# Pairs of attention levels side by side on TensorE, the odd one from copies that ScalarE makes

## The chip, the cores and the metric

One core of a Trainium2 chip runs the whole program. The time is the device time of one execution in microseconds (us). The kernel before is given by the median of 3 executions and by one profiled execution.

## The reference

A gated linear attention (B = 4, H = 8, S = 768, D = 48), whose output is the input of two expert layers, all in float32:

```
for t in range(S):
    cur = einsum('bhd,bhe->bhde', u * k_t, v_t)
    y_t = einsum('bhd,bhde->bhe', r_t, state + cur)
    state = w_t[..., None] * state + einsum('bhd,bhe->bhde', k_t, v_t)
x  = y as (B*S, H*D) = (3072, 384)
x2 = (sigmoid(x @ w_gate) * (x @ w_val)) @ w_out        # 384 -> 1536 -> 384
h2 = x2 @ w2_in                                         # 384 -> 2048
out = where(h2 > 0, h2, exp(min(h2, 0)) - 1) @ w2_out   # 2048 -> 384
```

## The kernel before

The sequence is cut into 6 blocks of 128 steps and each block into two halves of the batch; a half of a block is a "quarter" q, 12 in all (q = 2n + hf in block n). A quarter holds 16 heads, as 8 pairs of heads (`G = 8`), and most stages treat it in two parts, b = 0 and 1, of four pairs.

**Attention of one quarter** (`STAGES`, line 48). Tw, Tr, Tk transpose w, r and k; ScalarE takes them out of PSUM into `W`, `R` and `K`. VectorE forms products of decays (`DECAYS`, line 1078). The scores within a block come from six levels L1 to L6: level li (L = 2^li) multiplies the even runs of L columns of K with the odd runs of L columns of R (lines 721 to 735). Between two levels the next factor is multiplied in: GpSimd scales the even runs of K (`next_level_k`, line 593), VectorE the odd runs of R (`next_level_r`, line 1081). Both wait for the level's matmuls (`s_att`), since they change what these read, and TensorE's next level waits for both (`d_r` and `p_k`, lines 692 and 693). VectorE brings the scores of levels 1 to 3 into `A` with masked copies behind b = 1 of the level (line 1165), ScalarE those of levels 4 to 6 with plain copies (lines 890 to 918); for level 4 it also waits until level 3 is masked (line 896). Near entries, from dot products of neighbours, follow at KT (line 1120). KT transposes K back, Y multiplies by V and by the carried state, S makes the state's addition. Fills of PSUM by attention rotate over three banks.

**Expert layer 1** of block n ("dense") runs beside the attention of block n + 1. It is done in `SETS`: m = 0 and 1 are the halves of block 0, with matmuls of 256 columns, and m = 2 to 6 are the blocks 1 to 5, with 512. For each j of 12 there are three rows, g (gate), v (value) and o (output), and each is cut into three steps, "thirds", of three matmuls. ScalarE makes the sigmoid after g's last third (line 990) and hh, the high part of h, after v's last third (line 994, only for full width; for half width it follows the sigmoid of the next j). VectorE makes h = sigmoid x value after v's last third (line 1236), and hl, the low part, at a later o or g (line 1224). h, like the sigmoid, lies in `work`.

**Order of the work.** One list, `PROGRAM`, is followed by TensorE, ScalarE and VectorE, each in order; GpSimd follows the attention's part of it (`USES`). `spread` (line 145) puts the attention's steps among the dense thirds: each step has a share, `EVEN` (line 135) for full-width sets and `SHORT` (line 140) for half-width ones, that says how much of the dense work stands behind it. In `EVEN` the level steps have 2 behind b = 1 and nothing behind b = 0. The stretch in which block 1's attention (q = 2, 3) stands among half-width thirds is m = 1; blocks 2 to 5 (q = 4 to 11) are m = 2 to 5. In block 3 (m = 3) the second quarter's part of the list reads

```
... [Tk1] v6.0 v6.1 v6.2 o5.0 o5.1 [L1 L1] o5.2 g7.0 g7.1 g7.2 [L2 L2] v7.0 v7.1 v7.2 [L3 L3]
    o6.0 o6.1 o6.2 g8.0 [L4 L4] g8.1 g8.2 v8.0 v8.1 [L5 L5] v8.2 o7.0 o7.1 o7.2 [L6 L6] ...
```

(`v7.2` is the last third of row v, j = 7; `[L1 L1]` are the level's parts b = 0 and 1.) Blocks 2, 4 and 5 have the same order.

At the end of a set ScalarE copies x2 = the layer's output from PSUM to `work` (line 1002), SP stores it to DRAM (`store_x2`), and layer 2 reads it from there after all of layer 1. `xs` holds the attention's output y until it is split into the parts `xh` (ScalarE) and `xl` (VectorE, line 1216). SP issues all transfers, in its own order.

Of the kernel before, what the change touches and what calls it, by code (L numbers as in the profile page):

```python
# [13 lines left out]
def build(nc, r, k, v, w, u, w_gate, w_val, w_out, w2_in, w2_out, out):  # L14
# [47 lines left out]
    def cols(m):  # L62
# [9 lines left out]

    PARTS = [[("a", q, name, b) for name in (STAGES if q else FIRST) for b in range(1 if name == "X" else U)]
             for q in range(NQ)]
    USES = sum(PARTS, [])
    PLACE_OF = {use: x for x, use in enumerate(USES)}

# [12 lines left out]

    FILLS = [use for use in USES if not (shares(use[1], use[2]) and use[3] > 0)]
    BANKS, FILL_BEFORE, latest = {}, {}, {}
# [35 lines left out]
    for j in range(F1):  # L128
# [30 lines left out]
    for m in range(NS):  # L159
        room = len(THIRDS[m]) - (9 if len(SETS[m][1]) == 2 else 14)  # L160
        if m + 1 < NS:
            until = sum(len(part) for part in PARTS[:HALF * SETS[m + 1][0] + SETS[m + 1][1][-1] + 1]) + MORE.get(m, 0)
            beside = USES[done:until]
            done = until
            phase.update({step: m for step in beside})
            if m in MORE:
                cut = len(beside) - MORE[m]
                PROGRAM += spread(THIRDS[m], beside[:cut], room, SHORT)[:len(THIRDS[m]) + cut]


                last = PROGRAM.pop
                tail = [last() for _ in range(KC)][::-1]
                PROGRAM += [("x", m + 1)] + tail[:1] + beside[cut:] + tail[1:]
                over = {("d", m + 1, "g", 0, KC - 1): LATE[m][:KC], ("d", m + 1, "v", 0, KC - 1): LATE[m][KC:]}
            else:
                steps = spread(THIRDS[m], beside, room, EVEN if len(SETS[m][1]) == 2 else SHORT)
                for step in steps:
                    PROGRAM.append(step)
                    PROGRAM += over.get(step, [])
                over = {}  # L180
                PROGRAM += [("x", m + 1)] + LATE[m]
        else:
            PROGRAM += THIRDS[m] + LATE[m]
# [29 lines left out]
    with ctx:  # L213
# [3 lines left out]
        def sem(name):  # L217
            return ctx.enter_context(nc.semaphore(name))
# [59 lines left out]

        p_const, p_masks, p_zero = sem("p_const"), sem("p_masks"), sem("p_zero")
        p_shift, p_diag, p_k, p_sw = (sem(n) for n in ("p_shift", "p_diag", "p_k", "p_sw"))  # L280

# [75 lines left out]
        def scaled(q, li, b):  # L357

            return level(q, li, b) - 2 * (q - carried(q))


# [38 lines left out]
        def _(sp):  # L400
# [72 lines left out]
            def store_x2(m):  # L473
                n, halves = SETS[m]
                sp.wait_ge(a_x2, KC * (m + 1))
                for hf in halves:
                    t = slice(hf * TH, (hf + 1) * TH)
                    sp.dma_start(x2_dram[:, :, n * TOK + t.start:n * TOK + t.stop].rearrange("c p t -> p c t"), x2[:, :, t]
                                 ).then_inc(x2_stored[hf], 16)
# [44 lines left out]
            sp.wait_ge(p_sw, 2 * carried(NQ))  # L524
            sp.wait_ge(s_att, len(USES))
            load_x2(0)
# [13 lines left out]
        def _(pool):  # L540
# [60 lines left out]
            def attention(q, name, b):  # L601
                hf = q % HALF
                if name == "Tk":
                    pool.wait_ge(a_evac, EVAC * q + 4 + b + 1)
                    next_level_k(q, 0, b)
                elif name[0] == "L":
                    li = int(name[1:])
# [3 lines left out]
                elif name == "KT" and b == 1:  # L611
                    if q == HALF - 1:

                        pool.wait_ge(s_att, count("a", q, f"L{NL - 1}", 1))
                        pool.wait_ge(p_k, level(q, NL - 1, 1))
                        gp.memset(R[HP:P, 0], 0.0).then_inc(p_zero, 1)
                        pool.wait_ge(p_zero, 6)
                    if q >= HALF:
                        state_ready(pool, q - HALF)
# [19 lines left out]
        def _(pe):  # L639
# [29 lines left out]
            def attention(q, name, b):  # L669
                hf = q % HALF  # L670
                bank = ps[:, bank_of("a", q, name, b), :]
                pairs = range(b * PR, (b + 1) * PR)
# [15 lines left out]
                elif name[0] == "L":  # L688
                    li = int(name[1:])
                    L = 2 ** li  # L690
                    if not quarters(q):
                        pe.wait_ge(d_r, scaled(q, li - 1, b))
# [175 lines left out]
        def _(act):  # L868
# [3 lines left out]
            def attention(q, name, b):  # L872
                hf = q % HALF
                if name[0] == "T" or name == "KT":
# [13 lines left out]
                    else:  # L888
                        copy((None, K, W, KM)[x][:, g, :], src).then_inc(a_evac, 1)
                elif name[0] == "L" and int(name[1:]) >= NM:  # L890
                    li = int(name[1:])
# [41 lines left out]
                elif name == "Y" and q > 0:  # L933
# [46 lines left out]
            def layer1(m, kind, j, third):  # L980
# [14 lines left out]
                elif kind == "o" and j == F1 - 1:  # L995
# [78 lines left out]
        def _(dve):  # L1074
# [43 lines left out]
            def near_entries(x, own):  # L1118
# [4 lines left out]
                    near[own, 2 * x * PR:2 * (x + 1) * PR].unsqueeze(2).to_broadcast([n, 2 * PR, n // 2, 2]))  # L1123

            def attention(q, name, b):
                hf = q % HALF
                bank = ps[:, bank_of("a", q, name, b), :]
                pairs = slice(b * PR, (b + 1) * PR)
# [5 lines left out]
                elif name == "Tr":  # L1134
# [3 lines left out]
                    next_level_r(q, 0, b)  # L1138
                elif name[0] == "L":
                    li = int(name[1:])  # L1140
                    L = 2 ** li
                    if q > 0 or li < NL - 1:
# [6 lines left out]
                    if li < NL - 1 or q >= HALF:  # L1149
                        next_level_r(q, li, b)  # L1150
                    if b == 1 and li < NM:
                        C = COLS[li]
                        if li > 1:
                            dve.wait_ge(d_mask, masked(q, li - 1))
                        for c in range(TILES[li]):
                            own, half = slice(c * C, (c + 1) * C), slice(c * C // 2, (c + 1) * C // 2)
                            mask = masks[own, li, half].bitcast(I32).rearrange("p (i l) -> p i l", l=L).unsqueeze(1)
                            if quarters(q):
                                for e in range(2):
                                    head = ps[:, bank_of("a", q, name, e), :]  # L1160
                                    last = nc.vector.copy_predicated(
                                        blocks(A[own, :, e, own], L)[:, :, :, 1, :], mask.to_broadcast([C, G, C // (2 * L), L]),
                                        head[own, 0:G * C // 2].rearrange("p (g i l) -> p g i l", g=G, l=L))
                            else:
                                last = nc.vector.copy_predicated(  # L1165
                                    blocks(A[own, :, :, own].rearrange("p g e t -> p (g e) t"), L)[:, :, :, 1, :],
                                    mask.to_broadcast([C, 2 * G, C // (2 * L), L]),
                                    bank[own, 0:G * C].rearrange("p (x i l) -> p x i l", x=2 * G, l=L))
                            last.then_inc(d_mask, 1)
                    if name == "L5" and b == 0 and q != 1:  # L1170
                        near_pairs(q)
# [15 lines left out]
                elif name == "S" and b == 1 and q >= HALF:  # L1187
                    dve.wait_ge(p_sw, 2 * carried(q + 1))
                    state_ready(dve, q - HALF)
                    dve.wait_ge(s_att, count("a", q, name, b))  # L1190
                    new = bank[:, 0:G * D].rearrange("p (g d) -> p g d", g=G)
                    for e in range(2):
# [131 lines left out]
```

## Time and profile before

| | us |
|---|---|
| median of 3 executions | 1085.62 (1084.71 to 1086.37) |
| profiled execution, its time | 1086.29 |
| its span in the profile | 1084.6 |
| TensorE busy | 1054.7 |
| VectorE busy | 613.5 |
| ScalarE busy | 481.1 |
| GpSimd busy | 242.7 |

How to read the profile: PE is TensorE's matmuls, PEld its weight loads, DVE VectorE, ACT ScalarE, POOL GpSimd, SP the engine that issues transfers. A matmul's record is longer than the distance to the next, since matmuls overlap, so what matmuls cost is read from their starts. One float32 matmul of a level leaves two records. Layer 1's matmuls are on lines 814 (g and v) and 824 (o), the levels' on 728 (L1 to L5) and 734 (L6).

### The profile page before, as it was taken

The numbers are of one execution on the slowest core, as the hardware profiler recorded it, in microseconds if no ns is written. First come the engines' busy times: TensorE is split into PE (matmuls) and PEld (weight loads), VectorE is DVE, ScalarE is ACT, GpSimd is POOL, SyncE is SP. The second block draws the span as 40 slices with busy tenths as digits, with TensorE's granted clock in tenths as the row PEclk, the third lists the DMA queues.
The fourth block names the chain that finished last, engine by engine and source line by source line (L and its number), as shares of the span: only waits on it lengthen the run. The fifth ranks groups of instructions, "written<-read, shape, count | busy, mean of one in ns | idle before, by whom it ended". The sixth has DMA issues, their size and how long they took to land.

```text
span 1084.6 us, 20729 instructions
## 1 busy us (share of the span) xinstructions
PE 1054.7 (97%) x8455; PEld 914.7 (84%) x8455; DVE 613.5 (57%) x918; ACT 481.1 (44%) x902; POOL 242.7 (22%) x255
## 2 busy tenths in 40 slices
PE   7889899999999999999999999999999999999998
PEld 6788788787878887888788888899999999989998
DVE  6777986868486748665866333534334343333433
ACT  2647335433433343344334333745445454544543
POOL 8242753534153514451432000000000000000000
PEclk8999999999999999999999999999999999999999
DMA  7653440422143123403200412201001010010000
GB/s 133 123 138 82 81 71 19 67 40 32 43 56 52 21 55 45 65 6 67 34 5 2 134 59 74 88 1 59 2 1 59 1 59 1 1 59 1 30 1 29
DMA packets 146462, 51.38 MB, mean 47 GB/s; under 512 B 116256, under 2 KB 144064, under 8 KB 146368
## 3 DMA queue, kind: packets, MB, share of 16 engines
q1 hardware_dynamic: 146368, 50.06, 22.5%
q8 instruction: 67, 1.10, 0.4%
q14 instruction: 27, 0.22, 0.1%
HBM read 39.52 MB, written 9.44 MB: 45 GB/s over the span
## 4 chain that ended last, share of the span: by engine, by line
PE 86%; DVE 6%; issue 2%; ACT 1%; DMA 1%; SPq 0%; POOL 0%; DVEq 0%; POOLq 0%; ACTq 0%
PE ps L814 25%; PE ps L849 18%; PE ps L841 18%; PE ps L824 12%; PE ps L728 4%; PE ps L686 3%; PE ps L773 2%; PE ps L780 2%; PE ps L734 1%; DVE work L1236 1%; DVE RKW L1092 1%; DVE A L1165 1%; PE ps L788 1%; DVE hl L1224 1%; DVE A L1120 1%
## 5 line engine op out<-in xcount | busy, mean ns | idle before, releaser
L814 PE MATMUL ps<-xh,WS 128*128 128x512 f32 (+1 forms) x1008 | 251.9, 368 | 6.9 <-DVE WS L1246 5.6
L870 ACT ACTIVATE hh<-work 128x512 fp32r<-128x512 f32 (+1 forms) x180 | 108.5, 603 | 229.7 <-DVE work L1236 147.5
L814 PEld LDWEIGHTS ps<-xh,WS 128*128 128x128 f32 x1008 | 170.5, 188 | 35.7 <-DVE WS L1246 7.9
L849 PE MATMUL ps<-WS,hh 128*128 128x384 f32 x768 | 195.5, 335 | 0.6 <-DVE hl L1220 0.6
L841 PE MATMUL ps<-xh,WS 128*128 128x512 f32 x576 | 161.3, 392 | 0.0
L1263 DVE SCALAR_TENSOR_TENSOR work<-work,ps 128x512 f32<-128x512 f32 x96 | 66.0, 688 | 164.9 <-ACT work L1033 164.9
L824 PE MATMUL ps<-hh,WS 128*128 128x512 f32 (+1 forms) x504 | 158.0, 369 | 0.8 <-DVE hl L1224 0.8
L598 POOL TENSOR_TENSOR RKW<-RKW,WL 128x256 f32<-128x256 f32 x144 | 122.3, 868 | 140.6 <-PE ps L728 95.2
L849 PEld LDWEIGHTS ps<-WS,hh 128*128 128x128 f32 x768 | 139.8, 188 | 8.1 <-DVE hl L1220 1.1
L814 PE MATMUL ps<-xl,WS 128*128 128x512 f32 (+1 forms) x504 | 131.7, 370 | 0.0
L849 PE MATMUL ps<-WS,hl 128*128 128x384 f32 x384 | 128.8, 335 | 0.0
L841 PEld LDWEIGHTS ps<-xh,WS 128*128 128x128 f32 x576 | 107.0, 188 | 16.9
L1220 DVE TENSOR_TENSOR hl<-work,hh 128x512 fp32r<-128x512 f32 x96 | 66.5, 693 | 76.9 <-ACT hh L870 76.9
L824 PEld LDWEIGHTS ps<-hh,WS 128*128 128x128 f32 x504 | 91.5, 188 | 17.9 <-DVE hl L1224 3.0
L1031 ACT ACTIVATE work<-ps 128x512 f32<-128x512 f32 x96 | 57.2, 595 | 108.6 <-PE ps L841 108.6
L814 PEld LDWEIGHTS ps<-xl,WS 128*128 128x128 f32 x504 | 85.5, 189 | 13.5
L990 ACT ACTIVATE work<-ps 128x512 f32<-128x512 f32 (+1 forms) x84 | 45.2, 538 | 113.9 <-PE ps L814 111.7
L824 PE MATMUL ps<-hl,WS 128*128 128x512 f32 (+1 forms) x252 | 90.5, 359 | 0.0
L1092 DVE TENSOR_TENSOR RKW<-RKW,WL 128x512 f32<-128x512 f32 x100 | 80.6, 837 | 14.2 <-PE ps L728 13.9
L1236 DVE TENSOR_TENSOR work<-work,ps 128x512 f32<-128x512 f32 (+1 forms) x84 | 51.2, 609 | 64.3 <-PE ps L814 54.4
L841 PE MATMUL ps<-xl,WS 128*128 128x512 f32 x288 | 81.5, 391 | 0.0
L870 ACT ACTIVATE A<-ps 16x256 f32<-16x256 f32 (+6 forms) x124 | 54.9, 442 | 53.1 <-PE ps L728 24.4
(93 smaller groups left out, 1291.5 us busy)
## 6 DMA issues: line engine op xcount, KB each, us to landing
nat<-in_w_dram SPq DMA_DIRECT2D x24, 192.0 KB, 3.7
nat<-in_r_dram SPq DMA_DIRECT2D x24, 192.0 KB, 4.6
nat<-in_k_dram SPq DMA_DIRECT2D x24, 192.0 KB, 5.2
V<-in_v_dram SPq DMA_DIRECT2D x24, 192.0 KB, 4.7
x_scratch<-work SPq DMA_DIRECT2D x12, 384.0 KB, 3.2
nat<-x_scratch SPq DMA_DIRECT2D x6, 768.0 KB, 6.2
out_dram<-A SPq DMA_DIRECT2D x5, 768.0 KB, 4.3
RKW<-in_moe_w_in_dram SPq DMA_DIRECT2D x16, 192.0 KB, 2.5
```

The source lines that it names most:

```text
L598: gp.tensor_tensor(Kb[:, :, :, 0, :], Kb[:, :, :, 0, :], Wb[:, :, :, 1].to_broadcast([P, PR, P // (2 * L), L]), ALU.mult).then_inc(p_k, 1)
L814: last = mm(val(m, j) if second else ps[:, GATE, t], gate_w(a, second, j, c), xp[b][:, c, t], start=(i == 0 and c == 0), stop=(i == 2 and ...
L824: last = mm(acc(m, i), down_w(a, j, i), parts_of(hp[b], m, j), start=(j == 0 and at == 0 and not (halved(m) and i == 1)), stop=(j == F1 - ...
L841: last = mm(ps[:, UP2 + j % 4, :], up2_w(a, j, c), xp[b][:, c, :], start=(i == 0 and c == 0), stop=(i == 2 and c == KC - 1))
L849: last = mm(ps[:, ACC2 + b, 0:HD], hp[ap][:, j % 2, b * P:(b + 1) * P], down2_w(wp, j), start=(j == 0 and i == 0), stop=(j == F2 - 1 and i ...
L870: return nc.scalar.activation(o, i, ACT.Copy)
L990: nc.scalar.activation(sig[:, turn(m, j)], ps[:, GATE, t], ACT.Sigmoid).then_inc(a_sig, 1)
L1031: nc.scalar.activation(sig, ps[:, UP2 + j % 4, :], ACT.Relu, scale=-1.0).then_inc(a_relu, 1)
L1092: last = tt(Rb, Rb, Wb.unsqueeze(1).unsqueeze(3).to_broadcast([P, 2, n, L]), ALU.mult)
L1220: tt(hl[:, j % 2, :], h[:], f32(hh[:, j % 2, :]), ALU.subtract).then_inc(d_lo, 1)
L1236: tt(h[:, turn(m, j)], sig[:, turn(m, j)], val(m, j), ALU.mult).then_inc(d_h, 1)
L1263: nc.vector.scalar_tensor_tensor(h, sig, -1.0, ps[:, UP2 + j % 4, :], ALU.add, ALU.max).then_inc(d_elu, 1)
```

## The change

Three things change. First, in the quarters from q = 2 on (`paired`) the levels come in pairs. For an odd level ScalarE copies K's even runs into `KB` (the room of `W`, free after level 0's factor) and R's odd runs into `RB` (in `work`), step C; VectorE and GpSimd then scale R and K for the next level, step D; the odd level's matmuls read the copies and stand directly ahead of the even level's. The odd level's masked copies move behind b = 1 of the even level. C and D are steps of the list without work for TensorE, and `EVEN` gives them shares. Second, the set m = 1 is spread by `EVEN` too; only m = 0 keeps `SHORT`. Third, x2 is copied into `xs` instead of `work`: ScalarE's copies wait until `xl` of the next set is made, and the writes of y into `xs` wait for x2's store.

```
+    PAIRED = STAGES[:3] + sum(([f"C{i}", f"D{i}", f"L{i}", f"L{i + 1}"] for i in range(1, NL, 2)), []) + STAGES[-3:]
...
+    EVEN.update({(f"{x}{i}", b): n for i in range(1, NL, 2) for x, ns in (("C", (0.5, 0.7)), ("D", (0.5, 2.2))) for b, n in enumerate(ns)})
+    EVEN.update({(f"L{i}", b): 0 for i in range(1, NL, 2) for b in range(U)})
...
-                steps = spread(THIRDS[m], beside, room, EVEN if len(SETS[m][1]) == 2 else SHORT)
+                steps = spread(THIRDS[m], beside, room, EVEN)
...
-        x2 = work[:, 0:KC * TOK].rearrange("p (c t) -> p c t", c=KC)
+        RB = work[:, 0:G * P].rearrange("p (e g t) -> p e g t", g=G, e=2)
+        KB = W
...  GpSimd
+                elif name[0] == "D":
+                    li = int(name[1:])
+                    pool.wait_ge(a_copied, copied(q, li, b))
+                    pool.wait_ge(p_k, level(q, li - 1, b))
+                    next_level_k(q, li, b)
+                elif name[0] == "L" and not (paired(q) and int(name[1:]) % 2):
...  TensorE
+                    if paired(q) and li % 2:
+                        pe.wait_ge(a_copied, copied(q, li, b))
...
+                                if li % 2:
+                                    last = mm(bank[own, g * C:(g + 1) * C].rearrange("p (e t) -> p e t", e=2),
+                                              KB[:, g, own], RB[:, :, g, c * C // 2:(c + 1) * C // 2], start=True, stop=True)
+                                    continue
...  ScalarE
+                elif name[0] == "C":
+                    li = int(name[1:])
+                    L = 2 ** li
+                    pairs = slice(b * PR, (b + 1) * PR)
+                    if q == HALF and b == 0:
+                        act.wait_ge(p_zero, 8)
+                    act.wait_ge(p_k, level(q, li - 1, b))
+                    act.wait_ge(d_r, scaled(q, li - 1, b))
+                    copy(blocks(KB[:, pairs], L)[:, :, :, 0, :], blocks(K[:, pairs], L)[:, :, :, 0, :])
+                    for e in range(2):
+                        rows = slice(e * HP, (e + 1) * HP)
+                        last = copy(RB[rows, e, pairs].rearrange("q g (i l) -> q g i l", l=L), blocks(R[rows, e, pairs], L)[:, :, :, 1, :])
+                    last.then_inc(a_copied, 1)
...
+                        if set_of(q) > HALF or hf == 0:
+                            act.wait_ge(x2_stored[hf], 16 * max(q // HALF - 1, 1))
...
+                    if m + 1 < NS:
+                        act.wait_ge(d_xlo, KC * (m + 2))
                     for c in range(KC):
-                        copy(x2[:, c, t], acc(m, c)).then_inc(a_x2, 1)
+                        copy(xs[:, c, t], acc(m, c)).then_inc(a_x2, 1)
...  VectorE
+                elif name[0] == "D":
+                    li = int(name[1:])
+                    dve.wait_ge(a_copied, copied(q, li, b))
+                    dve.wait_ge(d_w, NL * q + li)
+                    dve.wait_ge(d_r, scaled(q, li - 1, b))
+                    next_level_r(q, li, b)
+                    if li == NL - 2 and b == 1:
+                        near_pairs(q)
...
+                    if paired(q):
+                        if b == 1:
+                            for x in (li - 1, li):
+                                if x < NM:
+                                    masked_copies(q, x)
```

With these shares `spread` gives, for the same quarter of block 3 (C, D with the part b behind the dot),

```
... [Tk.1] g6.1 g6.2 v6.0 v6.1 [C1.0] v6.2 [C1.1] o5.0 [D1.0] o5.1 [D1.1] o5.2 g7.0 g7.1 g7.2 [L1 L1 L2 L2]
    v7.0 v7.1 v7.2 [C3.0 C3.1] o6.0 o6.1 [D3.0 D3.1] o6.2 g8.0 g8.1 g8.2 [L3 L3 L4 L4]
    v8.0 v8.1 v8.2 [C5.0] o7.0 [C5.1] o7.1 [D5.0] o7.2 [D5.1] g9.0 g9.1 g9.2 [L5 L5 L6 L6] ...
```

and for the first quarter of the block `[L1 L1 L2 L2] g2.1 g2.2 v2.0 [C3.0] v2.1 [C3.1] v2.2 [D3.0] o1.0 [D3.1] o1.1 o1.2 g3.0 [L3 L3 L4 L4] g3.1 g3.2 v3.0 [C5.0] v3.1 [C5.1] v3.2 [D5.0] o2.0 [D5.1] o2.1 o2.2 g4.0 [L5 L5 L6 L6]`.

## Rows read from the trace of the kernel before

**Rows 1.** The page: engines (busy, share of the span, instructions), and TensorE's granted clock.
```profile
PE 1054.7 (97%) x8455; PEld 914.7 (84%) x8455; DVE 613.5 (57%) x918; ACT 481.1 (44%) x902; POOL 242.7 (22%) x255
...
PEclk8999999999999999999999999999999999999999
```

**Rows 2.** The page: the chain that ended last, by engine.
```profile
PE 86%; DVE 6%; issue 2%; ACT 1%; DMA 1%; SPq 0%; POOL 0%; DVEq 0%; POOLq 0%; ACTq 0%
```

**Rows 3.** TensorE's waits from 183 to 610 us (in total, times, longest).
```profile
PE ps L824 <- DVE hl L1224: 0.7, 4, 0.2
```

**Rows 4.** Block 3: busy us (instructions) of PE, PEld, DVE, ACT, POOL; clock; DMA share.
```profile
289.90:396.50 106.60, 106.44 (x966) 86.78 (x965) 72.84 (x101) 42.65 (x83) 40.15 (x40) 1.00 0.28 44
```

**Rows 5.** Waits of TensorE, and timelines of TensorE, VectorE, ScalarE, from 107 to 183 us.
```profile
PE ps L728 <- DVE RKW L1092: 3.8, 6, 1.2
PE ps L773 <- DVE A L1120: 3.0, 2, 1.7
...
117.83 0.87 PE L814 MATMUL ps<-xh,WS 128*128 128x256 f32 x6
118.89 0.28 PE L814 MATMUL ps<-xh,WS 128*128 128x256 f32 x1
...
117.41 0.42 DVE L1224 TENSOR_TENSOR hl<-work,hh 128x256 fp32r<-128x256 f32 x1
...
118.38 0.38 ACT L990 ACTIVATE work<-ps 128x256 f32<-128x256 f32 x1 [3.99 <-PE ps L814]
118.66 0.41 ACT L870 ACTIVATE hh<-work 128x256 fp32r<-128x256 f32 x1
```

**Rows 6.** Timeline of TensorE around a level (start, us, what); the last row's window ends early.
```profile
302.46 0.85 PE L814 MATMUL ps<-xh,WS 128*128 128x512 f32 x3
303.24 1.15 PE L728 MATMUL ps<-RKW 128*64 128x64 f32 x32
...
305.14 1.54 PE L814 MATMUL ps<-xh,WS 128*128 128x512 f32 x6
...
307.29 0.39 PE L728 MATMUL ps<-RKW 128*64 128x64 f32 x6
```

**Rows 7.** Line 728: duration of a record (min/median/max ns), all five levels.
```profile
L728 PE MATMUL ps<-RKW x1600: 218/222/274, 107.6 to 577.1; 128*64 128x64 f32 x178
```

**Rows 8.** Timeline of ScalarE in block 3; last, 128-column copies (busy, mean ns).
```profile
312.56 0.64 ACT L870 ACTIVATE hh<-work 128x512 fp32r<-128x512 f32 x1 [5.94 <-DVE work L1236]
313.10 1.52 ACT L870 ACTIVATE A<-ps 16x256 f32<-16x256 f32 x4
314.79 0.60 ACT L990 ACTIVATE work<-ps 128x512 f32<-128x512 f32 x1 [0.17 <-PE ps L814]
...
320.14 0.84 ACT L870 ACTIVATE RKW<-RKW 64x256 f32<-64x256 f32 x2 [0.37 <-PE ps L734]
...
L870 ACT ACTIVATE y<-ps 128x128 f32<-128x128 f32 x16 | 4.4, 272 | 0.0
```

**Rows 9.** Timelines at a set's end: VectorE's xl and ScalarE's x2.
```profile
392.34 1.89 DVE L1216 TENSOR_TENSOR xl<-xs,xh 128x512 fp32r<-128x512 f32 x3
...
394.87 1.58 ACT L870 ACTIVATE work<-ps 128x512 f32<-128x512 f32 x3 [1.61 <-PE ps L824]
```

**Rows 10.** Timeline of GpSimd in block 3: K's scaling behind the level of rows 6.
```profile
304.02 1.76 POOL L598 TENSOR_TENSOR RKW<-RKW,WL 128x256 f32<-128x256 f32 x2 [1.67 <-PE ps L728]
```

**Rows 11.** Timeline of VectorE in block 3: R's scaling, masked copies, h.
```profile
299.90 1.84 DVE L1092 TENSOR_TENSOR RKW<-RKW,WL 128x512 f32<-128x512 f32 x2
301.67 2.68 DVE L1165 COPY_PREDICATED A<-masks,ps 64x512 f32<-64x512 int32 x2
...
306.96 1.46 DVE L1165 COPY_PREDICATED A<-masks,ps 64x512 f32<-64x512 int32 x2
...
311.84 0.69 DVE L1236 TENSOR_TENSOR work<-work,ps 128x512 f32<-128x512 f32 x1
...
313.84 1.28 DVE L1092 TENSOR_TENSOR RKW<-RKW,WL 128x512 f32<-128x512 f32 x2
```

More of the change, by code:

```diff
@@ L70, in build, with paired @@
     FIRST = STAGES[:-2] + ["Z", "S", "X"]
-    PARTS = [[("a", q, name, b) for name in (STAGES if q else FIRST) for b in range(1 if name == "X" else U)]
-             for q in range(NQ)]
+    def paired(q):
+        return q >= HALF
+    PAIRED = STAGES[:3] + sum(([f"C{i}", f"D{i}", f"L{i}", f"L{i + 1}"] for i in range(1, NL, 2)), []) + STAGES[-3:]
+    PARTS = [[("a", q, name, b) for name in (PAIRED if paired(q) else STAGES if q else FIRST)
+              for b in range(1 if name == "X" else U)] for q in range(NQ)]
     USES = sum(PARTS, [])
-    PLACE_OF = {use: x for x, use in enumerate(USES)}
+    TENSOR = [use for use in USES if use[2][0] not in "CD"]
+    PLACE_OF = {use: x for x, use in enumerate(TENSOR)}
     GATE, VAL, ACC, ATTN = 0, 1, 2, 5
@@ L89, in shares @@
         return name in ("S", "Z") or name[0] == "L" and not quarters(q)
-    FILLS = [use for use in USES if not (shares(use[1], use[2]) and use[3] > 0)]
+    FILLS = [use for use in TENSOR if not (shares(use[1], use[2]) and use[3] > 0)]
     BANKS, FILL_BEFORE, latest = {}, {}, {}
@@ L279, in build @@
         p_const, p_masks, p_zero = sem("p_const"), sem("p_masks"), sem("p_zero")
+        a_copied = sem("a_copied")
         p_shift, p_diag, p_k, p_sw = (sem(n) for n in ("p_shift", "p_diag", "p_k", "p_sw"))
@@ L359, in scaled, with copied @@
             return level(q, li, b) - 2 * (q - carried(q))
+        def copied(q, li, b):
+            return (NL - 1) * (q - HALF) + (li - 1) + b + 1
         def state_ready(eng, q):
@@ L477, in store_x2 @@
                     t = slice(hf * TH, (hf + 1) * TH)
-                    sp.dma_start(x2_dram[:, :, n * TOK + t.start:n * TOK + t.stop].rearrange("c p t -> p c t"), x2[:, :, t]
+                    sp.dma_start(x2_dram[:, :, n * TOK + t.start:n * TOK + t.stop].rearrange("c p t -> p c t"), xs[:, :, t]
                                  ).then_inc(x2_stored[hf], 16)
@@ L524, in _ @@
             sp.wait_ge(p_sw, 2 * carried(NQ))
-            sp.wait_ge(s_att, len(USES))
+            sp.wait_ge(s_att, len(TENSOR))
             load_x2(0)
@@ L617, in attention @@
                         pool.wait_ge(p_zero, 6)
+                        pool.wait_ge(d_wlo, N1)
+                        for e in range(2):
+                            gp.memset(RB[(1 - e) * HP:(2 - e) * HP, e], 0.0).then_inc(p_zero, 1)
+                            pool.wait_ge(p_zero, 7 + e)
                     if q >= HALF:
@@ L670, in attention @@
                 hf = q % HALF
+                if name[0] in "CD":
+                    return
                 bank = ps[:, bank_of("a", q, name, b), :]
@@ L690, in attention @@
                     L = 2 ** li
-                    if not quarters(q):
+                    if paired(q) and li % 2:
+                        pe.wait_ge(a_copied, copied(q, li, b))
+                    elif not quarters(q):
                         pe.wait_ge(d_r, scaled(q, li - 1, b))
@@ L889, in attention @@
                         copy((None, K, W, KM)[x][:, g, :], src).then_inc(a_evac, 1)
+                elif name[0] == "C":
[7 more added lines that the diff above has]
+                    copy(blocks(KB[:, pairs], L)[:, :, :, 0, :], blocks(K[:, pairs], L)[:, :, :, 0, :])
+                    for e in range(2):
+                        rows = slice(e * HP, (e + 1) * HP)
+                        last = copy(RB[rows, e, pairs].rearrange("q g (i l) -> q g i l", l=L), blocks(R[rows, e, pairs], L)[:, :, :, 1, :])
+                    last.then_inc(a_copied, 1)
                 elif name[0] == "L" and int(name[1:]) >= NM:
@@ L1123, in near_entries, with masked_copies @@
                     near[own, 2 * x * PR:2 * (x + 1) * PR].unsqueeze(2).to_broadcast([n, 2 * PR, n // 2, 2]))
+            def masked_copies(q, li):
+                L = 2 ** li
+                C = COLS[li]
+                if li > 1:
+                    dve.wait_ge(d_mask, masked(q, li - 1))
+                for c in range(TILES[li]):
+                    own, half = slice(c * C, (c + 1) * C), slice(c * C // 2, (c + 1) * C // 2)
+                    mask = masks[own, li, half].bitcast(I32).rearrange("p (i l) -> p i l", l=L).unsqueeze(1)
+                    if quarters(q):
+                        for e in range(2):
+                            head = ps[:, bank_of("a", q, f"L{li}", e), :]
+                            last = nc.vector.copy_predicated(
+                                blocks(A[own, :, e, own], L)[:, :, :, 1, :], mask.to_broadcast([C, G, C // (2 * L), L]),
+                                head[own, 0:G * C // 2].rearrange("p (g i l) -> p g i l", g=G, l=L))
+                    else:
+                        bank = ps[:, bank_of("a", q, f"L{li}", 1), :]
+                        last = nc.vector.copy_predicated(
+                            blocks(A[own, :, :, own].rearrange("p g e t -> p (g e) t"), L)[:, :, :, 1, :],
+                            mask.to_broadcast([C, 2 * G, C // (2 * L), L]),
+                            bank[own, 0:G * C].rearrange("p (x i l) -> p x i l", x=2 * G, l=L))
+                    last.then_inc(d_mask, 1)
             def attention(q, name, b):
                 hf = q % HALF
-                bank = ps[:, bank_of("a", q, name, b), :]
                 pairs = slice(b * PR, (b + 1) * PR)
@@ L1138, in attention @@
                     next_level_r(q, 0, b)
-                elif name[0] == "L":
+                elif name[0] == "D":
                     li = int(name[1:])
-                    L = 2 ** li
+                    dve.wait_ge(a_copied, copied(q, li, b))
[4 more added lines that the diff above has]
+                        near_pairs(q)
+                elif name[0] == "L" and not (paired(q) and int(name[1:]) % 2):
+                    li = int(name[1:])
                     if q > 0 or li < NL - 1:
@@ L1150, in attention @@
                         next_level_r(q, li, b)
[L1151 to L1170, printed above, removed]
+                    if paired(q):
[3 more added lines that the diff above has]
+                                    masked_copies(q, x)
+                    elif b == 1 and li < NM:
+                        masked_copies(q, li)
+                    if name == "L5" and b == 0 and q == 0:
                         near_pairs(q)
@@ L1190, in attention @@
                     dve.wait_ge(s_att, count("a", q, name, b))
-                    new = bank[:, 0:G * D].rearrange("p (g d) -> p g d", g=G)
+                    new = ps[:, bank_of("a", q, name, b), 0:G * D].rearrange("p (g d) -> p g d", g=G)
                     for e in range(2):
```

1 line of the change is left out of this document (removed).

## The prediction

> **What bounds the kernel now.** The page first: TensorE is busy 97% of the span, from the second slice on at a granted clock of nine tenths or more, its level of 2.4 GHz, and ScalarE 44% [rows 1]; the chain that ended last runs over TensorE for 86% [rows 2]. The waits by stage then say how good that 97% is. In blocks 2 to 5 TensorE waits 0.7 us in 427 us [rows 3]; each such block is 106.6 us, of which 106.44 are busy [rows 4]. In block 1 (107 to 183 us), where the expert's matmuls have half the width, it waits 3.8 us for scaled R and 3.0 us for near entries [rows 5]. So in blocks 2 to 5 only work taken from TensorE can win time, and any new wait there is paid in full.
>
> What can be taken is the change from one kind of matmul to the other. A dense matmul follows the last by 0.23 us ((1.54 - 0.85)/3), a third of three by 0.69. A level's two halves are 32 records; from 6 of them (0.39) to 32 (1.15) the pitch is 0.029, so the records are worth 0.93. But from the dense third ahead (302.46) to the second run behind (305.14) are 2.68 us; less six pitches of dense work, 1.30 remain: the switch there and back costs 0.37 us beyond the records [rows 6].
>
> **The change part by part.** (1) Levels 1+2, 3+4, 5+6 stand together: three switches fewer in each of the ten quarters q = 2 to 11. 30 x 0.37 = 11.1 us less, 2.2 per block. The records stay the same in number. That odd levels read dense copies should change nothing: the 1600 records of levels 1 to 5, whose runs are from 2 to 32 columns long, take 218 ns at least and 222 in the median [rows 7]. I take 0, with 0.1 us a group on either side as bounds.
>
> (2) ScalarE gets 60 copy steps C of three copies with 256 columns each. The nearest row is its SBUF-to-SBUF copy of 64x256, 0.84 for two, 0.42 each [rows 8]: a step is 1.27 us. Bounds: 0.27 a copy, as the 128x128 one, to 0.64, as the 512-column one [rows 8]: 0.8 to 1.9 a step. The total of 76 us on an engine 44% busy would be covered; its place is not, because ScalarE works in order: the walk below. The Trainium skill ("ScalarE: Activation LUTs", What ACT_TABLE_LOAD costs) gives 186 ns + 0.833 ns per column and 93 ns of overlap back to back. By that a step is 1.01 us, and each wait priced at a C below would be 0.26 to 0.5 us shorter; the row, from this kernel, decides.
>
> (3) VectorE and GpSimd scale R and K of odd levels at D, behind the copies, instead of behind TensorE. No instruction is added or removed, but odd levels' masked copies move behind the even level's second half: levels 1 and 2 are masked in one go, and level 3 only at L4.
>
> (4) x2 goes to xs: ScalarE's three copies now wait for VectorE's xl, which starts at 392.34 and is done at 394.23, before they start at 394.87 [rows 9]. Nothing, 0.6 us of slack; if the cover went, a few tenths five times. The wait ahead of Y for the store of x2 is for one issued half a block earlier: nothing. SP's queue keeps its order, and its x2 store is issued at the same event.
>
> (5) Block 1 is spread by EVEN instead of SHORT: about 9 half-width thirds between groups.
>
> **The walk, blocks 2 to 5.** Times from the first matmul of L1+L2. Level 2's first half starts at 0.93 and is seen 0.78 later (GpSimd at 304.02 for a group at 303.24 [rows 6, 10]): 1.71. TensorE resumes dense work at 2.0; 9 thirds and both ends of the switch later, L3 is due: 2.0 + 6.2 + 0.2 = 8.4. The other engines from 1.71 on: VectorE's R scalings (301.67 - 299.90 = 1.77), level 1's masked copies 2.71, level 2's 1.49 [rows 11]: 7.7. Only then comes h of the dense row whose v third ended meanwhile (0.69): 8.4.
>
> In odd quarters (q = 5, 7, 9, 11; in block 3: v7.2 [C3][C3] o6.0 o6.1 [D3][D3] o6.2 g8.0-2 [L3]) ScalarE's program has hh of that row **ahead of** C3. hh ends at 9.04 [rows 8], C3 of half 0 at 10.3, of half 1 at 11.6. L3's half 0 starts at 10.4, **2.0 late**; half 1 at 11.7 instead of 10.87, **0.8**; level 4's half 1 needs R and K scaled from 11.6 on, side by side up to 1.2, **0.2**. Together 3.0. In even quarters the order is v2.0 [C3] v2.1 [C3] v2.2: C3 stands ahead of hh and starts at 4.4 (K scaled, sigmoid done), D3 ends at 9.8 just as level 4's half 1 is due: no wait.
>
> L4 to L5, in every quarter, from L3's first matmul: VectorE, after the low part at 2.1, scales R (1.28 to 1.77) to 3.6 and masks level 3 (1.46) to 5.1. ScalarE's four copies of level 4 wait for that mask: 6.65; sigmoid: 7.25; C5: 8.5 and 9.8 [rows 8, 11]. L5 is due at 8.4: **0.2**, its half 1 **0.8**, level 6's half 1 behind D5 **0.3**. Together 1.3. L6 to KT and Y, and Tk to L1, leave 2 us and more of room: nothing.
>
> A block: 3.0 + 2 x 1.3 - 2.2 = +3.4; four: +13.6.
>
> **Block 1.** A third of half-width matmuls is 3 x (0.87 - 0.28)/5 = 0.35 [rows 5], so a group is due only 5.4 after the last. C3 ends at 5.2 and 6.5: 0.7. VectorE's masks end at 7.7, then low part and h (0.42 each), D3 at 9.2 and 9.9 against 7.0 for level 4: 2.4. L4 to L5: mask, four copies, sigmoid and hh (0.38 + 0.41), C5 at 8.4 and 9.7 against 5.4: 3.0 + 0.4. About 6.5 a quarter, 13 in all; away go the present 3.8, 2.2 of switches, and some 1.0 of the 3.0 us before Y, which gets two thirds more: +6.0.
>
> **Sum.** 13.6 + 6.0 = +19.6 us. The profiled execution took 1086.29 (span 1084.6, 1.7 around it), 0.7 above the median 1085.62; from the median: **1105**. With C at 0.8 us every chain shrinks by 0.5 per C on it: waits of about 3.3 per block and 10 in block 1, +7: 1092. With C at 1.9: +32: 1118, which I think far, since the 64x256 row is the same kind of copy.
>
> **Rivals.** *A: the copies are always in time.* If hh does not hold C3 up (VectorE reaches h before the masks end, or they are shorter) and ScalarE gets level 4 out early, only switches go: 1085.6 - 11.1 = 1074.5. For it: ScalarE is idle over half the time and TensorE never waits in blocks 2 to 5. Against: VectorE's program has the masks ahead of h, and those two rows alone are 4.1 us. It decides as soon as the new waits fall under 2.2 us per block. 0.18.
>
> *B: it cancels.* Only the odd quarters' wait at L3, shortened by half, and little in block 1: 1.5 + 0.5 - 2.2 per block, +1: 1083 to 1088. 0.08.
>
> *C: R and K in each other's way.* A pair of R scalings takes 1.84 where K is scaled at the same time and 1.28 where it is not [rows 10, 11]. D releases both at one instant; if both then lose 0.55, each group whose second level waits for D adds up to 0.5, say 0.25 over the 30 groups, +7: 1112. The Trainium skill ("SBUF — State Buffer", Who interferes with whom) makes it an exclusive lock between VectorE with two SBUF inputs and GpSimd, which fully blocks the second; the stretched pair agrees. 0.12.
>
> *D: the program doesn't merge.* If TensorE stops between level 1 and level 2 for the semaphores, the switch is not saved: +11 more. Half 1 of a level follows half 0 today with no gap although it too waits for two semaphores (32 records in 1.15 us). 0.02.
>
> My forecast has 0.60. A measurement of this kernel tells about 0.2% (2 us) from no change. Slower: forecast, C, D and a little of B, 0.75; same 0.06; faster: A and a rest of B, 0.19. The range leaves out A and the far end of dear copies: 1082 to 1116; the forecast's own is 1092 to 1112.
>
> **What would show it.** After: blocks 2 to 5 last about 110 us each instead of 106.6; level groups of 64 records at about 2.2 us; ScalarE's waits before C for VectorE's h; TensorE's waits ahead of level matmuls, now 3.8 us, at about 35 (22 of them in blocks 2 to 5), most for ScalarE's copies, at the heads of the groups 3+4 (there in odd quarters only) and 5+6; copies of 256 columns at 0.42. Wrong if TensorE's waits in blocks 2 to 5 stay under 2 us each, or if h on VectorE comes ahead of level 1's mask.

## The result, and the profile after

| | before, us | after, us |
|---|---|---|
| median | 1085.76 (1084.71 to 1086.37, 4 runs) | 1111.99 (1109.53 to 1113.46, 4 runs) |
| profiled execution, its span | 1086.29, 1084.6 | 1113.23, 1111.5 |

The ratio is 1.023 (95% interval 1.021 to 1.025): 26.2 us slower. The forecast was 1105, in a range of 1082 to 1116.

The page of the changed kernel: engines, granted clock, and the chain that ended last.

```profile
PE 1061.9 (96%) x8455; PEld 925.8 (83%) x8455; DVE 615.4 (55%) x918; ACT 546.0 (49%) x1082; POOL 254.1 (23%) x257
...
PEclk8988899999999999999999999999999999999999
...
PE 60%; issue 11%; POOL 6%; DVE 3%; ACT 3%; POOLq 0%; DVEq 0%; ACTq 0%
```

Against [rows 1], TensorE's matmuls are as many, and its busy share fell by one point only; ScalarE has 180 more instructions, the copies of the steps C, and is busy for 65 us more. The chain says more than the shares: against [rows 2] TensorE has 60% of it instead of 86%.

Where the time went is read from the stores of x2, one at the end of each set. The timeline of SP, first of the kernel before, then of the changed one (start, us, what):

```profile
108.64 0.38 SPq L478 DMA_DIRECT2D x_scratch<-work  x1
182.62 0.37 SPq L478 DMA_DIRECT2D x_scratch<-work  x1
289.88 0.90 SPq L478 DMA_DIRECT2D x_scratch<-work  x2
396.48 0.91 SPq L478 DMA_DIRECT2D x_scratch<-work  x2
...
609.67 0.90 SPq L478 DMA_DIRECT2D x_scratch<-work  x2
```

```profile
109.92 0.38 SPq L498 DMA_DIRECT2D x_scratch<-xs  x1
197.05 0.37 SPq L498 DMA_DIRECT2D x_scratch<-xs  x1
307.08 0.90 SPq L498 DMA_DIRECT2D x_scratch<-xs  x2
416.81 0.90 SPq L498 DMA_DIRECT2D x_scratch<-xs  x2
...
636.29 0.90 SPq L498 DMA_DIRECT2D x_scratch<-xs  x2
```

Block 1 took 87.1 us instead of 74.0 (+13.2). Blocks 2 to 5 took 439.2 instead of 427.1 (+12.2), the last three 109.7 each instead of 106.6. The part before block 1 is 1.3 longer, the part behind block 5 0.3. That is 27.0, and the spans differ by 26.9.

TensorE's waits in blocks 2 to 5 of the changed kernel (in total, times, longest):

```profile
PE ps L761 <- ACT work L907: 10.6, 17, 1.5
PE ps L771 <- DVE RKW L1147: 1.6, 4, 0.5
```

Line 761 is an odd level on the copies. Against [rows 3], 0.7 us have become 13.4 in this listing, and the listing is short of the whole: from the starts of the matmuls, a clean group of 64 records costs 2.22 us beyond the dense work around it, where two single groups cost 2 x 1.29 = 2.58. So a merge saves 0.36 us, 2.2 per block. In block 3 the odd quarter's group 3+4 costs 4.88, the even quarter's group 5+6 3.01 and the odd one's 3.86: 2.66 + 0.79 + 1.64 = 5.1 us of waits. -2.2 + 5.1 is 2.9 of the 3.1 us per block.

The walk, as it happened in the odd quarter of block 3 (q = 7). Timelines of TensorE, VectorE, ScalarE and GpSimd:

```profile
367.29 1.15 PE L761 MATMUL ps<-work,RKW 128*64 128x64 f32 x32
368.27 1.10 PE L765 MATMUL ps<-RKW 128*64 128x64 f32 x32
...
377.26 0.69 PE L761 MATMUL ps<-work,RKW 128*64 128x64 f32 x16 [1.49 <-ACT work L907]
378.44 0.69 PE L761 MATMUL ps<-work,RKW 128*64 128x64 f32 x16 [0.49 <-ACT work L907]
...
368.95 1.77 DVE L1147 TENSOR_TENSOR RKW<-RKW,WL 128x512 f32<-128x512 f32 x2 [1.32 <-PE ps L765]
370.65 4.14 DVE L1196 COPY_PREDICATED A<-masks,ps 64x512 f32<-64x512 int32 x4
374.82 0.69 DVE L1307 TENSOR_TENSOR work<-work,ps 128x512 f32<-128x512 f32 x1
...
375.54 0.63 ACT L907 ACTIVATE hh<-work 128x512 fp32r<-128x512 f32 x1 [7.55 <-DVE work L1307]
376.08 0.40 ACT L907 ACTIVATE RKW<-RKW 128x256 f32<-128x256 f32 x1
376.38 0.82 ACT L907 ACTIVATE work<-RKW 64x256 f32<-64x256 f32 x2
...
369.00 2.26 POOL L618 TENSOR_TENSOR RKW<-RKW,WL 128x256 f32<-128x256 f32 x2 [1.91 <-PE ps L765]
```

It is read from TensorE's wait backwards. TensorE waits at 377.26 for the copies that began at 376.08. ScalarE had stood idle for 7.55 us. What the copies themselves need, K and R scaled for level 2, was there at 371.3 and 370.7, when GpSimd's and VectorE's rows end; from then on ScalarE waited for h alone, which hh ahead of the copies needs. h began at 374.82, as soon as the four masked copies ended, though its matmuls had been done for some three microseconds. The engine at 49% busy is late because its program has the wrong thing first.

### The profile page after: what moved, and what is told of

Same layout as the page of the kernel before. It is cut to its first block, busy times and chain, and to the rows that moved or that the text cites. A ratio compares the mean times of both kernels' runs of the same rounds, so it can differ in the third digit from the quotient of the medians.

```text
span 1111.5 us, 20956 instructions
## 1 busy us (share of the span) xinstructions
PE 1061.9 (96%) x8455; PEld 925.8 (83%) x8455; DVE 615.4 (55%) x918; ACT 546.0 (49%) x1082; POOL 254.1 (23%) x257
## 4 chain that ended last, share of the span: by engine, by line
PE 60%; issue 11%; POOL 6%; DVE 3%; ACT 3%; POOLq 0%; DVEq 0%; ACTq 0%
PE ps L886 18%; PE ps L878 17%; PE ps L851 13%; POOL RKW L618 6%; PE ps L861 6%; PE ps L810 2%; PE ps L817 1%; PE ps L717 1%; ACT hh L907 1%; DVE A L1196 1%; ACT RKW L907 1%; PE ps L825 1%; DVE work L1307 1%; DVE RKW L1147 1%; DVE hl L1295 1%
## 5 line engine op out<-in xcount | busy, mean ns | idle before, releaser
L851 PE MATMUL ps<-xh,WS 128*128 128x512 f32 (+1 forms) x1008 | 254.6, 371 | 9.7 <-ACT work L1043 5.1
L907 ACT ACTIVATE hh<-work 128x512 fp32r<-128x512 f32 (+1 forms) x180 | 108.6, 603 | 202.5 <-DVE work L1307 119.8
L851 PEld LDWEIGHTS ps<-xh,WS 128*128 128x128 f32 x1008 | 173.7, 192 | 39.8 <-DVE WS L1317 6.3
L618 POOL TENSOR_TENSOR RKW<-RKW,WL 128x256 f32<-128x256 f32 x144 | 134.4, 941 | 170.8 <-ACT work L907 104.8
L878 PEld LDWEIGHTS ps<-xh,WS 128*128 128x128 f32 x576 | 106.9, 188 | 17.0
L851 PEld LDWEIGHTS ps<-xl,WS 128*128 128x128 f32 x504 | 87.9, 193 | 14.8
L1295 DVE TENSOR_TENSOR hl<-work,hh 128x512 fp32r<-128x512 f32 (+1 forms) x84 | 66.1, 787 | 28.6 <-ACT hh L907 28.4
```

The costliest lines, as they stand in the source:

```text
L618: gp.tensor_tensor(Kb[:, :, :, 0, :], Kb[:, :, :, 0, :], Wb[:, :, :, 1].to_broadcast([P, PR, P // (2 * L), L]), ALU.mult).then_inc(p_k, 1)
L851: last = mm(val(m, j) if second else ps[:, GATE, t], gate_w(a, second, j, c), xp[b][:, c, t], start=(i == 0 and c == 0), stop=(i == 2 and ...
L878: last = mm(ps[:, UP2 + j % 4, :], up2_w(a, j, c), xp[b][:, c, :], start=(i == 0 and c == 0), stop=(i == 2 and c == KC - 1))
L907: return nc.scalar.activation(o, i, ACT.Copy)
L1295: tt(parts_of(hl, m, j), h[:, turn(m, j)], f32(parts_of(hh, m, j)), ALU.subtract).then_inc(d_lo, 1)
```

## The experiments

The differences are shown against the changed kernel unless said otherwise. All medians stand beside that of the kernel before on the same chip. Where a text says how much less than the changed kernel a run took, it compares with 1112.0 us, which was measured on another chip; the kernel before took 0.5 to 1.6 us more on the chips of the experiments than on that one, so these differences may be too small by as much.

**Masks behind h in odd quarters.**

```
+                elif (name, b) == ("C3", 1):
+                    for x in (1, 2):
+                        masked_copies(q, x)
...
-                        if b == 1:
+                        if b == 1 and li != 2:
```

> VectorE's masked copies of levels 1 and 2 stand at step C3, part 1, instead of behind L2; in odd quarters that is behind h, in even ones nothing changes. Theory (h held up by the masks holds up hh, and hh holds up C3): in blocks 2 to 5 the wait at L3 in odd quarters (2.7 us with those behind it) goes, and about 1.2 us come back at L4, whose scaling now stands behind the masks: 1.4 less per block, 5.6 in all, 1106 us against the changed kernel's 1112. Rival (the length of the copies alone makes the wait): no change, 1112.

Measured: 1106.2 us (1105.05 to 1107.93; before 1086.99), with blocks 3 to 5 of 108.1 or 108.2 instead of 109.7 us, 6.4 us in the four by their stores. That is the theory's number (1106). The rival's "no change" is out: the copies on ScalarE are as long as they were (414 and 419 ns in the mean) and the time fell all the same.

**Level 4's scores behind C5.**

```
-                elif name[0] == "L" and int(name[1:]) >= NM:
+                elif paired(q) and name == "L4":
+                    return
+                elif paired(q) and (name, b) == ("D5", 1) or name[0] == "L" and int(name[1:]) >= NM:
+                    name = "L4" if name == "D5" else name
```

> ScalarE's copies of level 4's scores stand at D5, part 1, behind C5, instead of at L4. Theory (they wait for level 3's mask and hold up C5): the 1.2 us at each group 5+6 go in blocks 2 to 5, 9.6 in all, and 2 to 4 in block 1: 1099 us. Rival (C5 is late because R's and K's scaling is late or the copies are long): 0 to 3 us less, 1109 to 1112.

Measured: 1102.6 us (1098.89 to 1104.79; before 1086.99): 9.4 less, outside what the rival allows, three quarters of what the theory said. Blocks 2 to 5 show where the rest is: 1.3 to 1.8 us less per block, not 2.4. In even quarters the group 5+6 has no wait any more. In the odd ones of blocks 2, 4 and 5 it keeps 0.7 us: their C5 also stands behind hh, which waits for h behind level 3's mask; the last experiment takes that away.

**Both moves together.**

> Both moves together. Theory: they are waits of different groups and add: 5.6 + 9.6 + 3 less, 1094 us, with about 1.2 us of waits left per block in blocks 2 to 5. Rival: one shift of slack serves both, so that the sum is below 10 us: 1102 or more.

Measured: 1093.4 us (1092.54 to 1094.26; before 1086.99), 18.6 less than the changed kernel. The medians' 5.8 and 9.4 add to 15.2 only, but the stores, the better measure, have 6.4 and 6.5 us in blocks 2 to 5 and 13.3 for both. So they are waits of different groups and do not share slack. Blocks take 106.4 us. What is left there is TensorE's wait for R's scaling at levels 4 and 6 of the odd quarters, 0.5 us each time by the listing.

**Copies of a quarter of the length.** One more line in step C: `pairs = slice(b * PR, b * PR + 1)`. It leaves three quarters of the copying out.

> C copies one pair of heads in four: copies of 64 columns instead of 256, so KB and RB are mostly stale and the odd levels' scores are wrong; everything else is as in the changed kernel. By the rows a step C falls from 1.27 to about 0.75 us. Theory (where C stands counts more than how long it is): L3 in odd quarters still waits about 1.4 us for hh, 5+6 about 0.3: 12 to 16 us less than the changed kernel, 1097 us, and not below 1092. Rival (length of the copies is all): every wait of blocks 2 to 5 goes and most of block 1's, 1080 to 1088.

Measured: 1104.5 us (1103.13 to 1108.06; before 1086.99), only 7.5 less, where 12 to 16 were expected. ScalarE by line and form, blocks 2 to 5 (busy, mean ns | idle before), of this kernel and then of the changed one:

```profile
L907 ACT ACTIVATE work<-RKW 64x64 f32<-64x64 f32 x96 | 23.9, 248 | 0.6
...
L907 ACT ACTIVATE RKW<-RKW 128x64 f32<-128x64 f32 x48 | 12.1, 253 | 0.5
```

```profile
L907 ACT ACTIVATE work<-RKW 64x256 f32<-64x256 f32 x96 | 39.7, 414 | 0.6
...
L907 ACT ACTIVATE RKW<-RKW 128x256 f32<-128x256 f32 x48 | 20.1, 419 | 0.5
```

The copies became 40% shorter (0.75 us a step instead of 1.25, as the sum of their records), and 1.7 us of 5.1 per block went. The rival is out by 16 us and more. My theory's own number was 7.5 us too low: nearly half of what the wait for the copies lost (10.6 to 4.0 us in the listing for blocks 2 to 5) came back as waits for R's and K's scaling at D, 5.0 us where they were 2.1. In block 1 only 2.8 us went. Three quarters of the copying is worth less than one reordering, the one of level 4's scores.

**Pairs from block 2 on only.** `paired(q)` is q >= 4, and set m = 1 is spread by SHORT. The copies for q = 2 and 3 are left out, and with them what their odd levels should read; the matmuls are as many and as long.

> Pairs only from block 2 (q = 4) on; block 1 has single levels and SHORT as before. Theory (block 1 lost 13 us, by its short thirds and by a clock that fell after a long wait): block 1 is back at 74 us and at the full clock, blocks 2 to 5 stay at 109.7: 1099 us. Rival (the fallen clock and the loss lie in the early part whatever block 1 does): 1104 or more.

Measured: 1099.1 us (1098.88 to 1100.27; before 1087.4). Block 1 takes 74.3 us, blocks 3 to 5 109.7. The two losses are independent. Block 1 got its old shares back together with its single levels, so which of the two cost it the time is not shown.

**x2 in xs alone**, on the kernel before, with the wait ahead of Y for x2's store and SP's store from `xs`, which are not shown.

```
-                    for c in range(KC):
-                        copy(x2[:, c, t], acc(m, c)).then_inc(a_x2, 1)
+                    if m + 1 < NS:
+                        act.wait_ge(d_xlo, KC * (m + 2))
+                    for c in range(KC):
+                        copy(xs[:, c, t], acc(m, c)).then_inc(a_x2, 1)
```

> The kernel before with one part of the change alone: x2 is copied to xs, with its waits. Theory: 0.6 us of slack cover the wait: same time within 1 us, 1085.7. Rival: ScalarE's wait for xl holds up the first sigmoid of each block: 0.3 to 1 us per block, 1087 to 1091.

Measured: 1087.12 us (12 runs) against 1087.4 (23 runs); ratio 1.000 (0.998 to 1.001). Blocks 3 to 5 take 106.6 us as before, to the tenth. The part costs nothing, as [rows 9] had it.

**hh behind C3, on ScalarE alone.**

```
                 elif kind == "v" and (not halved(m) or j == F1 - 1):
-                    high_part(m, j)
+                    if PROGRAM[PROGRAM.index(("d", m, kind, j, third)) + 1][2:] == ("C3", 0):
+                        late.append((m, j))
+                    else:
+                        high_part(m, j)
...
                     last.then_inc(a_copied, 1)
+                    if (name, b) == ("C3", 1) and late:
+                        high_part(*late.pop())
```

> ScalarE's program alone is changed: where hh stands directly ahead of C3 (odd quarters of blocks 2 to 5) it is made behind C3, part 1. VectorE keeps the masks ahead of h. Theory (hh ahead of C3 passes VectorE's delay on to TensorE): C3 starts at 4.4 us after the group instead of 9.0, and the 2.7 us of waits at 3+4 in odd quarters go, without the 1.2 us that moving the masks gave back: blocks of 107.1 us, 10.6 less in all, 1101.5. Rival (VectorE's load of masks and scaling is the limit, whatever ScalarE's order): D3 is late all the same, at most 4 us less, 1108 or more.

Measured: 1099.8 us (1097.22 to 1106.79; before 1086.28), 12.2 less. The same place in its timelines of ScalarE and TensorE:

```profile
367.16 0.42 ACT L907 ACTIVATE RKW<-RKW 128x256 f32<-128x256 f32 x1 [2.22 <-POOL RKW L618]
...
364.24 1.15 PE L761 MATMUL ps<-work,RKW 128*64 128x64 f32 x32
365.22 1.10 PE L765 MATMUL ps<-RKW 128*64 128x64 f32 x32
...
372.65 1.15 PE L761 MATMUL ps<-work,RKW 128*64 128x64 f32 x32
```

C3 now waits only for GpSimd's scaled K and begins 2.9 us after the group; the next group follows at 8.41 us, which is what the walk called due. Nothing about VectorE's load changed, so its load was not the limit. Blocks take 106.6 us, 3.1 less, where 2.7 were expected; the odd quarter's group 5+6 also lost 0.5 us of its wait. What the merges save, the groups 5+6 still lose (0.8 us in the even quarter, 1.1 in the odd one).

**The waits taken away one after the other.** First the masks of level 1 at C3, of level 2 behind D3, level 3's at L4 as before, level 4's scores behind C5, pairs from block 2 on (its block 1 leaves out the same copies as above):

> Pairs from block 2 on; level 1's masked copy at C3 part 1, level 2's behind D3 part 1, level 3's at L4; level 4's scores at D5 part 1. Theory (the switches are saved, and all waits of blocks 2 to 5 go): 24 groups merged at 0.36 us, 8.7 us less than before: 1077 us, with blocks of 104.4 us. Rival (waits only move on to the next dependence): 1081 to 1090.

Measured: 1085.8 us (12 runs; before 1087.4), ratio 0.999 (0.998 to 1.001): the rival's number, not the theory's 1077. The odd quarter's last group in its timeline of TensorE:

```profile
367.96 0.69 PE L761 MATMUL ps<-work,RKW 128*64 128x64 f32 x16 [0.16 <-ACT work L907]
369.13 0.69 PE L761 MATMUL ps<-work,RKW 128*64 128x64 f32 x16 [0.49 <-ACT work L907]
369.65 0.64 PE L771 MATMUL ps<-RKW 128*64 128x64 f32 x16
370.74 0.69 PE L771 MATMUL ps<-RKW 128*64 128x64 f32 x16 [0.46 <-DVE RKW L1150]
```

The groups 1+2 and 3+4 have no wait any more; this one is late and broken into sets of 16 records. There it is again: level 3's mask ahead of h, hh ahead of C5. So the last version, its difference against the one just described:

```
-                elif (name, b) == ("C3", 1):
-                    masked_copies(q, 1)
+                elif (name, b) in (("C3", 1), ("C5", 1)):
+                    masked_copies(q, int(name[1:]) - 2)
...
-                        if b == 1 and li == 4:
-                            masked_copies(q, 3)
+                        pass
```

(and q = 2, 3 read `K` and `R` themselves on TensorE again.)

> Pairs from block 2 on; masked copies of level 1 at C3 part 1, of level 2 behind D3 part 1, of level 3 at C5 part 1; level 4's scores at D5 part 1. Against the run with level 3's mask at L4, whose groups 5+6 in odd quarters still waited 1.6 us: theory (level 3's mask ahead of h, hh ahead of C5): that wait goes too; blocks of 104.5 us, 8.5 less than the kernel before, 1078. Rival (the wait moves to the next dependence in odd quarters): 106 us a block, 1084 to 1087.

Measured: 1080.1 us (1077.13 to 1089.08, 12 runs) against 1086.28 (17 runs), ratio 0.995 (0.993 to 0.998): faster than both kernels, by half a per cent against the kernel before. The theory had 1078, the rival 1084 or more. Its timeline of TensorE at that place, and busy time by stage (us; busy us and instructions of PE, PEld, DVE, ACT, POOL):

```profile
350.71 1.15 PE L761 MATMUL ps<-work,RKW 128*64 128x64 f32 x32
...
359.12 1.15 PE L761 MATMUL ps<-work,RKW 128*64 128x64 f32 x32
...
367.53 1.15 PE L761 MATMUL ps<-work,RKW 128*64 128x64 f32 x32
368.51 1.24 PE L771 MATMUL ps<-RKW 128*64 128x64 f32 x32
...
291.30:396.10 104.80, 104.61 (x965) 86.69 (x964) 72.95 (x101) 55.37 (x119) 40.51 (x40) 1.00 0.29 45
```

Three groups 8.41 us apart, six times 32 records with no wait between; a block takes 104.8 us against [rows 4]'s 106.6. That 1.8 is the whole of the merges' 2.2 but for 0.4. The four blocks together are 7.5 us shorter; the medians differ by 6.2.

## Why the prediction was right, and where its sizes were off

The time lies in the range because the mechanism was the predicted one in blocks 2 to 5; that it lies 7 us above 1105 comes from block 1, whose loss was taken at less than half. Against the sum, block 1 cost 7.2 us more, blocks 2 to 5 cost 1.4 less, and the parts ahead of block 1 and behind block 5, for which the sum had no term, cost 1.6.

**The switch's price (part 1): right.** 0.37 us a merge was worked out from one level, 0.36 measured; the last version shows nearly all of it as time.

**The copies (part 2): the place right, the length 0.1 too high.** A step took 1.13 us (376.08 to 377.20) and not 1.27: the first copy of 64 partitions starts 0.1 us before the one of 128 ends, the second follows the first without overlap. The Trainium skill ("ScalarE: Activation LUTs", What ACT_TABLE_LOAD costs) gives, by its formula, an estimate of 399 ns for 256 columns, and an overlap of 93 ns. Here the copies took 414 and 419, and the overlap came once in three copies, so the truth lay between page and row.

**The walk at 3+4 (odd quarters): right.** From the group's start, the masks were predicted to be done at 7.7 us and were at 7.5, hh at 9.04 and 8.9; L3 was predicted to start at 10.4 and did at 9.97, where 8.4 was due and 8.41 is what a group without a wait has. The waits were 3.0 and 2.7. Even quarters: no wait predicted, none seen.

**The walk at 5+6: right in the mean.** 1.3 a group was predicted in every quarter; measured were 0.8 in the even and 1.6 in the odd one, 1.21 in the mean. The second move shows that it was ScalarE's wait for the mask. In the odd quarters hh ahead of C5, which the walk had not placed there, is a part of it.

**Blocks 2 to 5:** +13.6 predicted, +12.2 measured. TensorE's waits ahead of level matmuls were to be 22 us there; by the starts of the matmuls they are four times 5.1, 20 us, while the listing has 12.7.

**Block 1: right in sign, half in size.** +6.0 predicted, +13.2 measured; this is the term that failed. Its waits, and the timeline of TensorE in the first quarter (q = 2), of the changed kernel:

```profile
PE ps L765 <- DVE RKW L1147: 7.6, 4, 3.5
PE ps L851 <- ACT work L1043: 3.9, 3, 1.8
PE ps L761 <- ACT work L907: 3.2, 5, 0.9
PE ps L810 <- DVE A L1175: 1.9, 2, 1.4
...
112.63 0.61 PE L851 MATMUL ps<-xh,WS 128*128 128x256 f32 x3 [1.60 <-ACT work L1043]
113.17 1.15 PE L761 MATMUL ps<-work,RKW 128*64 128x64 f32 x32
115.70 1.29 PE L765 MATMUL ps<-RKW 128*64 128x64 f32 x32 [1.38 <-DVE RKW L1147]
...
125.11 1.98 PE L765 MATMUL ps<-RKW 128*64 128x64 f32 x32 [3.54 <-DVE RKW L1147]
...
129.11 0.84 PE L851 MATMUL ps<-xl,WS 128*128 128x256 f32 x3
129.75 0.84 PE L851 MATMUL ps<-xh,WS 128*128 128x256 f32 x3
```

Waits of 16.6 us instead of [rows 5]'s 6.8 and 0.5 of smaller ones: 9.3 more, less 2.2 for six merges, is 7.1. Two of them the walk had missed. The sigmoid stands behind two steps C on ScalarE, and a dense matmul on line 851 waits for it (3.9 us; I had asked only whether C waits for the sigmoid). And low parts of half width, 0.42 in [rows 5], took up to 1.99 beside GpSimd's three long products, as here on VectorE and GpSimd:

```profile
113.06 1.99 DVE L1295 TENSOR_TENSOR hl<-work,hh 128x256 fp32r<-128x256 f32 x1 [3.57 <-ACT hh L907]
...
122.40 1.60 DVE L1295 TENSOR_TENSOR hl<-work,hh 128x256 fp32r<-128x256 f32 x1
...
112.94 1.82 POOL L598 TENSOR_TENSOR prod<-nat 128x768 f32<-128x768 f32 x1
...
121.91 1.81 POOL L593 TENSOR_TENSOR shift<-shift,nat 128x768 f32<-128x768 f32 x1
```

The Trainium skill ("SBUF — State Buffer", Who interferes with whom) says that an instruction of VectorE with two inputs from SBUF and one of GpSimd that reads it exclude each other for their whole length. These ends (115.05 behind 114.76, 124.00 behind 123.72) agree.

**Rival C** names that mechanism, and its number, 1112, is the measured one, but that is a coincidence. C put the loss at D, 0.25 us in each of 30 groups on top of the forecast, 24 of them in blocks 2 to 5; these came out 1.4 us under the forecast. R's scaling took 0.84 us there in the mean before and after. What did grow is K's scaling (0.89 to 0.99) and the low part of h (0.82 to 0.90), so C's effect is there in small.

The other part of block 1's loss is the clock. Busy time, granted clock (the third figure from the right) in two stretches of block 1:

```profile
124.10:130.90 6.80, 5.79 (x50) 5.67 (x51) 6.11 (x9) 0.53 (x2) 1.72 (x2) 0.50 0.71 116
175.30:178.70 3.40, 3.40 (x52) 3.28 (x50) 2.91 (x6) 2.44 (x5) 2.62 (x4) 0.50 0.01 2
```

The clock was at its lower level of 1.2 GHz for 10.2 us; three matmuls took 0.64 us from start to start instead of 0.35. It fell at 124.1, while TensorE waited, from 121.6 to 125.1. If half of the working time in there is lost, from 125.1 on, that is 2.9 + 1.7 = 4.6 us; by the 0.35 instead of 0.64 it is 4.2. 7.1 + 4.6 = 11.7 of 13.2; 1.5 us or a little more stay open, and the listing of waits, short of the whole in blocks 2 to 5, may be so here. The lower level appears in block 1 in all six profiled kernels that pair there, for 7 to 14 us, and in none of the five with single levels there; with them the time came back. That the waits bring it about is likely by this, but no run held the waits and changed the clock.

**x2 in xs and its waits (part 4): right**, 0. **Rival A** (only switches go) is what the last version comes to in blocks 2 to 5, once the order is mended; the point I had named, waits under 2.2 us per block, held: the version before it still had 1.6, and its blocks 3 to 5 took 106.2 to 106.3 us against 106.6. **Rival B** fell, since the wait at L3 was not halved and block 1 lost 13 us. **Rival D** fell: level 2 follows level 1 without a gap (368.27 behind 367.29).

## What to carry to other kernels

An engine's share of busy time says nothing of whether a step put into its program will be on time: look at what stands ahead of it in that program, and at what that waits for. Two engines that work in order and wait for each other pass a delay on twice; here 4.1 us of masked copies on VectorE, which TensorE needs for the first time at level 4, where it fills level 1's bank of PSUM again, 4.2 us after they ended, held up TensorE by way of an instruction on ScalarE that the copies did not need. When work is bundled for TensorE, what becomes ready at once on the other engines has to be ranked by who waits for it, and the rest put behind it: the same operations in another order made 1112 us into 1093, and with level 3's mask moved too and block 1 left as it had been they made 1080.

## What the runs showed of the hardware

The part before block 1, whose matmuls and order the later changes do not touch, ended at 107.6 to 111.9 us in the profiled executions, and TensorE's clock was at its lower level there for 10 to 24 us, in two or three stretches that differ from run to run. The time at that level does not explain the end by itself: with 20 us of it the part ended at 108.6 in one run and at 111.9 in another. Single runs of one kernel lie up to 12 us apart (1077.13 to 1089.08), which is more than most parts of this change are worth; only the profiled ones show where, so that the early part makes this spread is likely and not shown. The lengths of blocks 3 to 5, read from the stores, agree to 0.1 us between profiled kernels that do not differ there (106.6 twice, 109.7 twice) and are the better measure. A switch of TensorE from dense matmuls of 512 columns to the levels' small ones and back costs 0.36 us beyond their own pitch; about a third of it falls behind the group, on the first dense third (behind the level of [rows 6] it starts at 304.32, 0.82 us ahead of the next, where 0.69 is the pitch).
